# The last term of the first channel product as two 64-row matmuls at the seam of neighbouring blocks

**Trace summary.** One profiled execution on the slowest core, in us unless ns is written; L12 is line 12 of the kernel. 1 busy time (PEld: TensorE's weight loads), 2 busy tenths in 40 slices (PEclk: granted clock), 3 DMA queues, 4 the chain that ended last, 5 costly groups with the idle time before them and its releaser, 6 DMA issues.

```text
span 278.6 us, 5247 instructions
## 1 busy us (share of the span) xinstructions
PE 261.3 (94%) x1996; PEld 243.4 (87%) x1996; DVE 164.7 (59%) x391; ACT 114.3 (41%) x213; POOL 78.3 (28%) x97
## 2 busy tenths in 40 slices
PE   2978799999999999999999999999999999999995
PEld 1977688677899999999999987999999999999884
DVE  5488777586858656646874204637653168653572
ACT  2653655497645253363423224321222332232631
POOL 3135588713857333471004000000040000040400
PEclk9999999999999999999999999999999999999999
DMA  7699987975874402200000010000000100000012
GB/s 225 168 273 319 309 252 203 299 250 173 187 225 117 125 2 87 70 3 1 0 2 0 24 51 0 0 2 0 0 2 9 61 2 1 0 2 0 25 49 71
DMA packets 25849, 25.01 MB, mean 90 GB/s; under 512 B 13920, under 2 KB 21824, under 8 KB 25824
## 3 DMA queue, kind: packets, MB, share of 16 engines
q1 hardware_dynamic: 21408, 17.97, 23.2%
q10 hardware_dynamic: 4416, 6.70, 7.3%
HBM read 22.65 MB, written 2.02 MB: 89 GB/s over the span
## 4 chain that ended last, share of the span: by engine, by line
PE 82%; issue 5%; ACT 5%; DVE 3%; POOL 3%; DMA 1%; ACTq 0%; POOLq 0%; DVEq 0%
PE shared L1164 31%; PE h_ps L1317 23%; PE hv_ps L1183 3%; PE hv_ps L1187 3%; PE h_ps L1251 2%; PE s_ps L1251 2%; PE s_ps L1206 2%; PE s_ps L1216 2%; PE shared L1278 2%; PE shared L1238 1%; POOL qs L611 1%; PE shared L1331 1%; PE h_ps L1379 1%; PE shared L1457 1%; PE shared L1228 1%
## 5 line engine op out<-in xcount | busy, mean ns | idle before, releaser
L1097 DVE SCALAR_TENSOR_TENSOR h_lo<-shared,h_hi 128x384 fp32r<-128x384 f32 x48 | 26.6, 557 | 39.3 <-ACT h_hi L824 39.1
L1317 PE MATMUL h_ps<-ch_hi,h_hi 128*128 128x320 f32 x144 | 45.4, 315 | 0.0
L824 ACT ACTIVATE h_hi<-shared 128x384 fp32r<-128x384 f32 x48 | 23.3, 488 | 52.5 <-PE shared L1164 49.4
L1317 PE MATMUL h_ps<-ch_hi,h_lo 128*128 128x320 f32 x144 | 44.5, 309 | 0.0
L1317 PE MATMUL h_ps<-ch_lo,h_hi 128*128 128x320 f32 x144 | 44.3, 308 | 0.0
L1164 PE MATMUL shared<-u_hi,ch_hi 128*128 128x384 f32 x96 | 33.0, 344 | 1.1 <-DVE h_lo L1097 0.6
L1164 PE MATMUL shared<-u_lo,ch_hi 128*128 128x384 f32 x96 | 32.5, 338 | 0.0
L1164 PE MATMUL shared<-u_hi,ch_lo 128*128 128x384 f32 x96 | 32.4, 338 | 0.0
L1032 DVE SCALAR_TENSOR_TENSOR gate<-x,conv_sb,gate 128x384 f32<-128x384 f32 x44 | 27.6, 635 | 2.2 <-ACT gate L848 1.2
L1317 PEld LDWEIGHTS h_ps<-ch_hi,h_hi 128*128 128x128 f32 x144 | 27.1, 188 | 0.4 <-issue 0.2
L1317 PEld LDWEIGHTS h_ps<-ch_lo,h_hi 128*128 128x128 f32 x144 | 27.1, 188 | 0.0
(11 more groups left out here) (190 smaller groups left out, 550.8 us busy)
## 6 DMA issues: line engine op xcount, KB each, us to landing
G_all<-G_scratch SPq DMA_DIRECT2D x11, 512.0 KB, 5.2
o_sig<-on ACTq DMA_DIRECT2D x2, 960.0 KB, 6.3
k_in<-kT SPq DMA_DIRECT2D x24, 80.0 KB
q_in<-qT SPq DMA_DIRECT2D x24, 80.0 KB
v_in<-vn SPq DMA_DIRECT2D x12, 160.0 KB, 6.1
stage<-ch ACTq DMA_DIRECT2D x3, 640.0 KB, 5.8
out<-o_sb SPq DMA_DIRECT2D x12, 160.0 KB, 1.9
kn_in<-kn SPq DMA_DIRECT2D x10, 160.0 KB, 5.9
```

Source lines behind the costliest of these rows:

```text
L824: act.activation(h_hi[i % 3][:], ps_of(key)[:, 0:T], ACT.Relu).then_inc(hi_ready, 1)
L1097: took(dve.scalar_tensor_tensor(out=h_lo[i % 3][:], in0=ps_of(key)[:, 0:T], scalar=0.0, in1=h_hi[i % 3][:].bitcast(F32), op0=ALU.max, op1= ...
L1317: last = pe.matmul(h2_ps[t][:, 0:DM], a[:, tile_cols(t)], w[:, f, :], start=(f == 0 and n == 0), stop=(f == FT - 1 and n == 2))
```

**Starting point.**

| what | value |
|---|---|
| three runs | 279.95, 280.9, 281.16 us |
| profiled execution | 280.42 us, span 278.6 us |
| TensorE busy | 261.3 us (94%), granted clock 1.00 |
| VectorE, ScalarE, GpSimd busy | 164.7, 114.3, 78.3 us |
| first channel product, value and projection (L1164), share of the chain that ended last | 31% |
| second channel product (L1317), share of that chain | 23% |

**Computes.**

```python
def _moe_ref(x, w_tok1, w_tok2, w_ch1, w_ch2):      # x: (2, 768, 320), w_ch1: (320, 1536)
    xt = x.transpose(0, 2, 1)
    h = np.maximum(xt @ w_tok1, 0.0) @ w_tok2
    u = x + h.transpose(0, 2, 1)
    h2 = np.maximum(u @ w_ch1, 0.0) @ w_ch2
    return (u + h2).astype(np.float32)
```

**Modification.** The low part of `ch1_st` changes places in every odd block: there rows 0 to 63 hold the low part and rows 64 to 127 the high part. The term `u_lo` x high part then needs 64 rows alone, the lower ones in an even block and the upper ones in an odd block. For a block f in `joined(q)` this term of f and that of f + 1 are issued one behind the other, into the two shared banks; the second opens the bank of f + 1, whose other seven terms follow later. These are five pairs per token tile: blocks 1-2, 3-4, ... 9-10 for q = 0 and 0-1, 2-3, ... 8-9 for the others. The two blocks outside keep the full matmul. No other product may stand between the two of a pair in `jobs`, so one turn moves from step 2 to step 1, another from 2 to 3, and the first value product from step 8 to step 7.

```diff
--- before.py
+++ after.py
@@ -62,13 +62,19 @@
 ATT_STEPS = NC + 1
 ATT_AT = {0: 0, 2: 1, 4: 2, 6: 3, 8: 4, 10: 5, 11: 6}
 
-TURN_AT = {2: (0, 1), 3: (2,)}
+TURN_AT = {1: (0,), 3: (1, 2)}
 CONV_AT = {3: (0, 0), 4: (0, 1), 5: (1, 0), 6: (1, 1), 7: (2, 0), 8: (2, 1)}
 SIG_AT = {5: 0, 7: 1, 9: 2}
-VAL_AT = {8: 0, 9: 1, 10: 2}
+VAL_AT = {7: 0, 9: 1, 10: 2}
 OUT_AT = {11: (0,), 12: (1, 2)}
 
 MASK_BANK = 2
+
+
+def joined(q):
+
+    return range(1, FT - 2, 2) if q == 0 else range(0, FT - 2, 2)
+
 
 GC = NC * B * H
 
@@ -548,10 +554,9 @@
             pairs, stacked = hi_lo_of(p)
             alone = not (pairs and stacked)
             if alone and stacked and which in (0, 1):
-                raw, st = stacked
-                half = slice(which * raw.shape[1] // 2, (which + 1) * raw.shape[1] // 2)
-                eng.tensor_tensor(st[64:P, half], raw[64:P, half], st[64:P, half].bitcast(F32),
-                                  ALU.subtract).then_inc(split[p], 1)
+                raw, st = [t.rearrange("p (k two c) -> p two k c", two=2, c=P)[64 - 64 * which:P - 64 * which, which]
+                           for t in stacked]
+                eng.tensor_tensor(st, raw, st.bitcast(F32), ALU.subtract).then_inc(split[p], 1)
                 return
             if stacked and which in ("both", "stacked"):
                 raw, st = stacked
@@ -1292,9 +1297,26 @@
                 return terms + [(st[:, cols], x_hi[:, 2, :]), (st[:, cols], x_lo[:, 2, :])]
 
             def channel_hidden(q, f):
-                ps = begin(("ch1", q, f))
-                products(ps[:, 0:T], over_model(ch1_hi, ch1_lo, ch1_st, tile_cols(f), u_hi[q % 2], u_lo[q % 2])
-                         ).then_inc(shared_full, 1)
+
+                key, hi, lo = ("ch1", q, f), u_hi[q % 2], u_lo[q % 2]
+                second = f - 1 in joined(q)
+                ps = ps_of(key) if second else begin(key)
+                terms = over_model(ch1_hi, ch1_lo, ch1_st, tile_cols(f), hi, lo)
+
+                def low(f):
+                    r = slice(64, P) if f % 2 else slice(0, 64)
+                    return ch1_st[r, tile_cols(f)], lo[r, 2, :]
+
+                if second or f in joined(q):
+                    terms.pop()
+                for n, (w, x) in enumerate(terms):
+                    last = pe.matmul(ps[:, 0:T], w, x, start=(n == 0 and not second),
+                                     stop=(n == len(terms) - 1 and f not in joined(q)))
+                if f in joined(q):
+                    last = pe.matmul(ps[:, 0:T], *low(f), start=False, stop=True)
+                last.then_inc(shared_full, 1)
+                if f in joined(q):
+                    pe.matmul(begin(("ch1", q, f + 1))[:, 0:T], *low(f + 1), start=True, stop=False)
 
             def channel_out(q, fs):
```

**Estimate beforehand.** The prediction took TensorE to bound the kernel where the change acts. It summed 280.9 + 0.8 us for the pairs, less a little for another form that follows the scores, to 281.3 us, range 278.3 to 282.6 us.

**Effect.** New time over old: 1.021, so slower.

The changed kernel takes 286.66 us (median of four runs, 285.9 to 287.66) against 281.03 us (279.95 to 281.26) before: a ratio of 1.021, 95% interval 1.0169 to 1.0251. It is slower by 5.6 us. Of all runs of this document one is left out of its median: a run of the kernel with all turns at step 3 took 301.93 us at a granted clock of 0.852, in a slower state of the chip that the others don't show. The profiled execution took 286.71 us, with a span of 284.9 us.

A forecast was written before the change was run, and what follows sets the result against it.

The forecast's parts named there:

- What bounds the kernel: Where the change acts, TensorE is busy 25.00 of 25 us (125 to 150 us); VectorE has 7 us to spare.
- Whether a pair overlaps: Second batch's scores: eight overlapped pairs would take 0.98 us of the 1.09 measured, so pairs of 64-row matmuls do overlap.
- entering the 64-row form costs 0.10 us, and the 0.11 us left of the 1.09 is stagger and leaving it: From the second batch's scores: a pair in the first channel product costs 0.38 us, where it cost 0.34.
- its 0.122 us a pair: First batch's scores, on all rows: nine instructions take 1.10 us, 0.122 each, used as the time of one overlapped pair.
- its 0.8: First channel product: 20 pairs, each 0.04 us longer, make the kernel 0.8 us longer.
- The faster outcome that the prediction named: Switching form costs 0.05 us for both ends; the pairs save 2.4 us, kernel 278.5 us; faster by over 0.5%: chance 0.30.
- 0 to 0.3 us of stalls, and little from the moves otherwise: Earlier second bank and moved turns and values need VectorE about 1.3 us sooner; its spare time leaves 0 to 0.3 us.
- the chance given to slower: Whole kernel slower by over 0.5%: chance 0.27, beside 0.43 for within 0.5%.

**Why the prediction was wrong.**

The main cause of the 5.6 us: each of the 20 pairs leaves the 128-row form of TensorE and comes back, which costs 0.39 us, while the overlap of its two matmuls saves 0.17 us. That is 20 x 0.22 = 4.3 us. It is shown by three things: the distances around a pair add up to 0.88 us where the kernel before has 0.49; with a lone 64-row matmul in every block, and so nothing paired, an undisturbed token tile grew by 4.65 us for 12 visits, 0.39 each; and with every pair issued twice a visit grew by 0.18 us only. The second cause is the moves of turns that the pairs need: with them alone the kernel took 282.56 us, 1.7 us over the 280.88 of the kernel before run beside it. The two make 6.0 us; 5.6 us was measured, and 5.8 us against those 280.88.

- What bounds the kernel: the prediction said TensorE, with what is won or lost in its stream going to the end. That held: the third token tile, in which TensorE waits for nothing between the blocks in either kernel, grew by 1.00 us for five pairs, near the 5 x 0.22 us that their distances give.
- Whether a pair overlaps: it said yes, from the scores of the second batch. That held. The two start within 0.01 us, and a further pair costs 0.18 us, one streaming. The Trainium skill, TensorEngine Tiling (Array Packing), Key Properties, says that different tiles can load weights and multiply in parallel; the trace agrees, with both weight loads of the pair at 140.82 us and the matmuls at 140.82 and 140.83 us.
- **The step that failed first: "entering the 64-row form costs 0.10 us, and the 0.11 us left of the 1.09 is stagger and leaving it", 0.38 us for a pair.** The 1.09 us are those of eight pairs in the scores of the second batch. A pair measured 0.56 us (0.34 + 0.22). Each change of form costs about 0.10 us ahead of the first matmul of the new form and about 0.10 us behind its start: 0.2 us in, 0.2 us out. In the trace the weight load of that first matmul starts together with it and not one matmul ahead; that this is what costs the time behind its start is likely and was not tested. The scores of the second batch, in the kernel before, hold three of the four parts, and the prediction read only the first right. Start to start their pairs follow each other at 0.11 us, but the second pair stands 0.21 us behind the first, and the next work 0.20 us behind the last: 0.10 us more behind the entry and 0.09 us more ahead of the exit, 0.19 us inside the 1.09. The prediction had 0.11 us for them, because its 0.122 us a pair was a mean with a change of form in it: in the first batch too the matmuls follow each other at 0.11 us, and the work behind the last one of the nine stands 0.20 us off. The fourth part, behind the start of the next form, lies outside the 1.09 us and was taken as nothing. Then the prediction shaved about 0.4 us off its 0.8 because another form follows the scores, where that was a reason to add.
- The Trainium skill, TensorEngine Tiling (Array Packing), Key Properties, says that changing the tiling mode, not just the tile, drains the engine. This trace agrees with it: 0.09 to 0.10 us more ahead of the first matmul of the new form than in a stream of one form, and about 0.10 us more behind its start.
- The faster outcome that the prediction named, 0.05 us for both ends because the weights of the other rows might be loaded during the pair, falls: the load of the next full matmul starts at 141.19 us, together with its matmul, and both ends cost 0.39 us.
- **The second step that failed: "0 to 0.3 us of stalls, and little from the moves otherwise".** It was 1.7 us, and the forecast of 281.3 us had nothing for it. The prediction looked at VectorE's spare time over a whole stretch. The stall doesn't come from a busy VectorE but from the order of banks at the start of a token tile, where no second channel product stands between the blocks: with a turn between blocks 1 and 2 in the two alternating banks, block 2 has to wait for block 1 to go through ScalarE and VectorE (0.50 + 0.57 us), and only 0.33 us of transposes cover that. Read start to start, block 2 comes 1.09 us later than the kernel before goes on behind a turn. The rest of the moves behaved as forecast: the value product one step earlier cost nothing.
- The range ended at 282.6 us and the chance given to slower was 0.27. The trace of the kernel before allowed a sharper view: the three parts that its scores show, 0.10 + 0.10 + 0.09 = 0.29 us, are more than the 0.17 us that a pair saves, so slower was the likeliest outcome.

**What to carry to other kernels.**

Price a change of tile form on TensorE at both of its ends and on both sides of each end, and set it against what the visit saves: here 0.39 us for a visit, 0.17 us saved by each pair of 384 columns, so by these numbers a visit of one pair loses and one would need three pairs in it to win. That is worked out from the runs; no kernel with three different pairs in a visit was run. Look at the start of the weight load: where it falls together with its matmul and not one matmul ahead, the stream was broken. Read a wait from start to start: idle time counted from a matmul's modelled end was 0.84 us where 1.09 us were lost. When work moves in an order that alternates between two banks, check at each place whose release the next product now waits for, and what stands between, above all where the stage has just begun.

**What the hardware showed that was not expected.**

- The cost of a visit does not depend on what runs in it: 0.37 us from a lone 64-row matmul to the next full one, 0.37 us from a pair, and 0.55 us from two pairs, of which 0.18 us are the second pair's streaming.
- Where a change of form is due anyway, a visit ahead of it adds 0.20 us and not 0.39: the lone 64-row matmul ahead of attention work stands 0.27 us behind one matmul and 0.37 us ahead of the next, where 0.17 and 0.27 us had been. Where the work behind is in the 64-row form itself, the way out costs nothing: the one lone 64-row matmul ahead of the second batch's scores stands 0.01 us ahead of the first score, and the way from the last full matmul to that score is 0.28 us, where it had been 0.44.
- Behind fp32 transposes on all rows, the first matmul of the second channel product also takes longer to its successor, though only in part: 0.24 us in place of 0.15 in the kernel before, at 225.01 us, with no extra time ahead of it. Why was not tested.
